# One PSUM bank for all rounds of a Strassen-like first layer, and a bank of its own for the low-rank sums

**Profile.** One profiled execution on the slowest core, in us unless ns is written; L12 is line 12 of the kernel. 1 busy time (PEld: TensorE's weight loads), 2 busy tenths in 40 slices (PEclk: granted clock), 3 DMA queues, 4 the chain that ended last, 5 costly groups with the idle time before them and its releaser, 6 DMA issues.

```text
span 1324.3 us, 25209 instructions
## 1 busy us (share of the span) xinstructions
PE 1296.7 (98%) x9792; PEld 1161.9 (88%) x9792; DVE 691.7 (52%) x1213; ACT 556.4 (42%) x1147; POOL 251.8 (19%) x333
## 2 busy tenths in 40 slices
PE   6999999999999999999999999999999999999998
PEld 4898899888988997899889889998989999999997
DVE  7759246824863455755545644543643443434434
ACT  4533333423333435655545545444633333333332
POOL 5412111210221145500000000003920111001110
PEclk9999999999999999999999999999999999999999
DMA  9224302420431149444455435327623553245521
GB/s 317 65 74 127 121 1 73 129 88 2 112 97 44 42 134 312 157 176 175 136 191 203 152 132 191 140 82 276 235 83 156 207 207 121 102 192 207 196 90 49
DMA packets 107537, 185.20 MB, mean 140 GB/s; under 512 B 46432, under 2 KB 54752, under 8 KB 107168
## 3 DMA queue, kind: packets, MB, share of 16 engines
q1 hardware_dynamic: 96624, 148.19, 33.2%
q0 software_dynamic: 10800, 35.40, 7.1%
HBM read 112.77 MB, written 70.78 MB: 139 GB/s over the span
## 4 chain that ended last, share of the span: by engine, by line
PE 91%; DVE 4%; ACT 1%; DMA 1%; issue 1%; POOL 1%; SPq 0%; DVEq 0%; ACTq 0%
PE ps L1212 20%; PE ps L1213 19%; PE ps L1214 19%; PE ps L1394 9%; PE ps L1393 9%; PE ps L1392 9%; PE ps L1254 1%; PE ps L1229 1%; DMA qk_in<-in_qkv 1%; PE ps L1239 1%; PE ps L1383 1%; PE ps L1371 1%; POOL c1w L724 1%; PE ps L1314 1%; PE ps L1356 1%
## 5 line engine op out<-in xcount | busy, mean ns | idle before, releaser
L1392 PE MATMUL ps<-u_items,c1w 128*128 128x256 f32 x848 | 240.4, 283 | 1.2 <-POOL c1w L724 1.2
L1394 PE MATMUL ps<-u_items,c1w 128*128 128x256 f32 x848 | 240.4, 284 | 0.0
L1393 PE MATMUL ps<-u_items,c1w 128*128 128x256 f32 x848 | 240.3, 283 | 0.0
L1212 PE MATMUL ps<-c,hid 128*128 128x512 f32 x576 | 228.9, 397 | 0.0
L1213 PE MATMUL ps<-c,hid 128*128 128x512 f32 x576 | 227.2, 394 | 0.0
L1214 PE MATMUL ps<-c,hid 128*128 128x512 f32 x576 | 224.5, 390 | 0.0
L1147 DVE TENSOR_TENSOR prods<-prods 128x512 f32<-128x512 f32 x72 | 52.3, 727 | 266.5 <-ACT prods L957 266.5
L1392 PEld LDWEIGHTS ps<-u_items,c1w 128*128 128x128 f32 x848 | 162.2, 191 | 11.7 <-POOL c1w L724 1.6
L1393 PEld LDWEIGHTS ps<-u_items,c1w 128*128 128x128 f32 x848 | 162.2, 191 | 9.2
L1394 PEld LDWEIGHTS ps<-u_items,c1w 128*128 128x128 f32 x848 | 162.2, 191 | 0.0
L1214 PEld LDWEIGHTS ps<-c,hid 128*128 128x128 f32 x576 | 108.3, 188 | 24.9
(11 more groups left out here) (145 smaller groups left out, 2789.8 us busy)
## 6 DMA issues: line engine op xcount, KB each, us to landing
items_d<-u_items SPq DMA_DIRECT2D x63, 512.0 KB, 3.5
u_items<-items_d SPq DMA_DIRECT2D x43, 512.0 KB, 9.2
qk_in<-in_qkv SPq DMA_DIRECT2D x36, 512.0 KB, 4.0
late_items<-items_d SPq DMA_DIRECT2D x20, 512.0 KB, 11.7
zx_raw<-x SPq DMA_DIRECT2D x36, 256.0 KB, 3.3
xu<-x SPq DMA_DIRECT2D x36, 256.0 KB, 2.9
u_d<-xu SPq DMA_DIRECT2D x36, 256.0 KB, 3.3
part_d<-o_sb POOLq DMA_DIRECT2D x36, 256.0 KB, 2.7
```

Of the source, the lines that this page charges most:

```text
L1212: nc.tensor.matmul(outs, lh, rh, start=first, stop=False)
L1392: nc.tensor.matmul(o, hi, u[:, 0, c], start=first and c == 0, stop=False, skip_group_check=True)
L1393: nc.tensor.matmul(o, hi, u[:, 1, c], start=False, stop=False, skip_group_check=True)
L1394: last = nc.tensor.matmul(o, lo, u[:, 0, c], start=False, stop=stop and c == 1, skip_group_check=True)
```

**Old kernel.**

| | before |
|---|---|
| median of three runs | 1324.61 us |
| the profiled execution | 1325.99 us |
| its span | 1324.3 us |
| TensorE matmuls (PE) busy | 1296.7 us (98%) |
| weight loads (PEld) busy | 1161.9 us (88%) |
| VectorE busy | 691.7 us (52%) |
| ScalarE busy | 556.4 us (42%) |
| GpSimd busy | 251.8 us (19%) |
| granted TensorE clock | 0.999 |

**Task.**

```python
def _moe2_ref(x, U, V, w_ch1, w_ch2):       # x: (8, 576, 512), U: (576, 32), V: (32, 576)
    xt = x.transpose(0, 2, 1)
    h = xt @ U @ V
    u = x + h.transpose(0, 2, 1)
    ch = np.maximum(u @ w_ch1, 0.0) @ w_ch2  # w_ch1: (512, 2048), w_ch2: (2048, 512)
    return (u + ch).astype(np.float32)
```

**Change tried.** All four rounds go to bank 4 in the order r1, r2, r3, r4, and each waits for the eviction of the round before it. The low-rank sums get bank 5, and wait there only for VectorE's addition of the sum before; the turns keep bank 6. The items are renumbered and made in the order in which the rounds now want them. ScalarE evicts in the same order; VectorE's first additions (`uu`) wait for two evictions instead of three, and `cc` for three, with the third now being r3's.

```diff
-B11, T2, T3, B22, B21, T1, T4 = range(ITEMS)
+B11, T2, B21, T1, T3, B22, T4 = range(ITEMS)
...
-        at("r3", "turn_u", t)
+        at("r2", "turn_u", t)
...
-    for place in ("r1", "a", "r3", "b", "r2", "c", "r4", "d"):
+    for place in ("r1", "a", "r2", "b", "r3", "c", "r4", "d"):
...
-            extra[2] += [("item", (nxt, T3)), ("item", (nxt, B22)), ("item", (nxt, B21))]
-            extra[3].append(("item", (nxt, T1)))
+            extra[2] += [("item", (nxt, B21)), ("item", (nxt, T1))]
+            extra[3] += [("item", (nxt, T3)), ("item", (nxt, B22))]
...
-        for n, step in enumerate(("e1", "e3", "e2", "e4")):
+        for n, step in enumerate(("e1", "e2", "e3", "e4")):
...
                     elif step == "e3":
-                        act.wait_ge(round_done, 4 * a + 2)
+                        act.wait_ge(round_done, 4 * a + 3)
...
-                        nc.scalar.copy(prods[:, 4:6], ps[:, 5].rearrange("p (e n) -> p e n", e=2)).then_inc(evicted, 1)
+                        nc.scalar.copy(prods[:, 4:6], ps[:, 4].rearrange("p (e n) -> p e n", e=2)).then_inc(evicted, 1)
                     elif step == "e2":
-                        act.wait_ge(round_done, 4 * a + 3)
+                        act.wait_ge(round_done, 4 * a + 2)
...
-                bank = 4 + t % 2 if t < 4 else 6
+                bank = 4 + t % 2 if t < 4 else 5
...
                     if step == "uu":
-                        dve.wait_ge(evicted, 4 * a + 3)
+                        dve.wait_ge(evicted, 4 * a + 2)
...
                     elif step == "cc":
                         dve.wait_ge(uu_done, a + 1)
+                        dve.wait_ge(evicted, 4 * a + 3)
...
                 if n >= 4:
-                    bank = 6
-                    pe.wait_ge(turned_out, n)
+                    bank = 5
+                    pe.wait_ge(u_ready, n)
...
                         if k:
-                            pe.wait_ge(evicted, 4 * k - 1)
+                            pe.wait_ge(evicted, 4 * k)
...
-                    elif step == "r3":
-                        if k:
-                            pe.wait_ge(evicted, 4 * k)
-                        item_ready(b, T3)
-                        product(k, b, 0, 5, S3, T3, True, True)
-                        item_ready(b, B22)
-                        product(k, b, 1, 5, S4, B22, False, True).then_inc(round_done, 1)
                     elif step == "r2":
                         pe.wait_ge(evicted, 4 * k + 1)
...
+                    elif step == "r3":
+                        pe.wait_ge(evicted, 4 * k + 2)
+                        item_ready(b, T3)
+                        product(k, b, 0, 4, S3, T3, True, True)
+                        item_ready(b, B22)
+                        product(k, b, 1, 4, S4, B22, False, True).then_inc(round_done, 1)
                     elif step == "r4":
-                        pe.wait_ge(evicted, 4 * k + 2)
+                        pe.wait_ge(evicted, 4 * k + 3)
                         item_ready(b, T4)
-                        product(k, b, 0, 5, A22, T4, False, True).then_inc(round_done, 1)
+                        product(k, b, 0, 4, A22, T4, False, True).then_inc(round_done, 1)
```

More of the change, by code:

```diff
@@ L263, in dve_slot @@
             before += [("item", (nxt, T2)), ("combine", (nxt, 3))]
-            after += [("item", (nxt, T3)), ("item", (nxt, B22)), ("item", (nxt, B21)), ("item", (nxt, T1))]
+            after += [("item", (nxt, B21)), ("item", (nxt, T1)), ("item", (nxt, T3)), ("item", (nxt, B22))]
     if z:
@@ L618, in _ @@
                 if s == 0:
-                    for e in range(T3, ITEMS):
+                    for e in range(B21, ITEMS):
                         store_item(b, e)
@@ L910, in item_step @@
                 elif b >= 1:
-                    act.wait_ge(round_done, 16 * b - 4 + {T3: 2, B22: 2, T1: 3, T4: 4}[e])
+                    act.wait_ge(round_done, 16 * b - 4 + {T1: 2, T3: 3, B22: 3, T4: 4}[e])
                     act.wait_ge(item_stored[e], 16 * b)
@@ L937, in slot @@
                     elif step == "h11":
-                        act.wait_ge(evicted, 4 * a + 3)
+                        act.wait_ge(evicted, 4 * a + 2)
                         if a >= 1:
@@ L961, in slot @@
                             act.wait_ge(l21_done, a)
-                        nc.scalar.copy(prods[:, 6], ps[:, 5, 0:NW]).then_inc(evicted, 1)
+                        nc.scalar.copy(prods[:, 6], ps[:, 4, 0:NW]).then_inc(evicted, 1)
                     elif step == "turn_u":
@@ L994, in _ @@
             last.then_inc(lr_rounded, 1)
-            for e in (T2, T3, B22, B21, T1):
+            for e in (T2, B21, T1, T3, B22):
                 item_step(0, e)
@@ L1199, in _ @@
             run(PAIRS - 1, None, last_pair_steps())
-            for e in (T2, T3, B22, B21, T1):
-                if e == T3:
+            for e in (T2, B21, T1, T3, B22):
+                if e == B21:
                     combine(0, 3)
```

**Effect.** About level: a run takes 0.35% more time than it did.

| | before | after |
|---|---|---|
| median | 1324.61 us (7 runs) | 1329.42 us (7 runs, 1327.51 to 1330.15) |
| ratio | | 1.0035, 95% interval 1.0024 to 1.0047 |
| the profiled execution | 1325.99 us | 1327.51 us |
| its span | 1324.3 us | 1325.8 us |
| granted TensorE clock | 0.999 | 1.000 |

The kernel became slower by 4.8 us. The two profiled executions lie only 1.5 us apart, because the one of before is a long one of its kind and the one of after the shortest of its kind; the experiments show why.

What follows compares the result with a forecast made beforehand. TensorE was taken to bound the last two thirds of the run. New waits of 2.8 + 2 + 5, less 1.4 (low-rank wait gone) and 2 (earlier VectorE sums), gave about +6.4 us: 1331.0 us, range 1326.0 to 1339.0.

Steps and rivals of the forecast that it cites:

- Direction and mechanism: Slower, chance 0.76: a round must wait until the round just before it is copied out of the same bank.
- Slots where ScalarE is on time lose nothing: In a quiet slot ScalarE's copy is done at 979.02, 0.6 us ahead of the next round; no loss expected.
- The third slot, forecast 2.8 us: First eviction ends at 549.06, while the next round started at 546.29: about 2.8 us of new TensorE wait.
- The change of weights, forecast 2 us: ScalarE idles 3.19 us for GpSimd's addition, then casts weights; the late second eviction costs about 2 us.
- Other slots, forecast 5 us: First slot, without chunks to hide an eviction, and some five slots with weight casts ahead of one: 5 us allowed.
- the term of which the forecast expected 2 us: VectorE gets its first sums a round earlier, which should return about 2 us of the lateness.

**Why the prediction was right, and which of its terms were not.**

The forecast was 1331.0 us, 6.4 us slower than before; the kernel took 1329.42 us, 4.8 us slower. Direction and mechanism were right. The sum came near partly because errors cancelled.

**The main cause** is the lost distance: a round now waits until ScalarE has copied the round just before it out of the bank. The second round adds to what the first left there, and in the new order only one chunk of the second layer, six matmuls 0.23 us apart, lies between the two; before, a whole round and a second chunk lay there as well. ScalarE is late with that copy in the first three of the 72 slots, where its queue holds casts of items and weights, and TensorE now stands still for it: 3.5 us in three waits, 2.05 us of them in the third slot, which grew by 2.18 us. With the new order alone, rounds three and four back in a bank of their own and the low-rank sums back beside the turns, those waits stay (3.8 us). The single bank adds waits of the same kind, for the fourth copy of the slot before and, at the change of weights, for the second copy: with the low-rank sums beside the turns in both, one bank takes 2.2 us more in the slots of the traces than two. The order alone took 1329.64 us (four runs), about as long as the whole change, but its loss is another one: 2.2 of its 4.3 us by slots lie in 28 slots where the low-rank sum waits for the turned tile, and that wait the changed kernel has lost. The Trainium skill, "PSUM — Partial Sum Buffer", section "PSUM bank collisions raise a hardware error", says that a matmul must not write a bank while another engine reads it in the same partitions; so within one bank the wait can't be dropped, only hidden. No run here shows such a collision, since all keep the waits.

**A second part is the clock.** In one execution of the changed kernel the granted clock fell from 1.00 to 0.50, the 1.2 GHz level, at the end of the 2.04 us for which TensorE stood still in the third slot, and stayed there until about 550 us: products 0.21 us apart instead of 0.12, and a slot of 15.29 us instead of 13.79. In another execution with the same wait it did not fall. That most executions pay it is inferred: eight of 13 had a mean clock of 0.999 or less and took 1329.20 us or more, the other five took 1328.89 or less. With the wait filled by matmuls that nobody reads, nine of eleven kept a mean clock of 1.000 and the median was 1328.19 us. The prediction said nothing of this. It is worth 1.5 us in the one trace that shows it, and 1.2 to 1.7 us of the 4.8 by the medians, whose intervals overlap. That the clock falls with rest agrees with the Trainium skill, "TensorE: Matmul & The Clock Gate", section "What's actually happening", by which a gate passes half of the pulses when the array has been little used; the 0.50 of the trace is that level. Why the same rest left it alone in another execution stays open.

**Slots where ScalarE is on time lose nothing: right.** The copy takes 0.59 us and the chunk covers it; the last 34 slots take 359.04 us before and after, 10.56 us each.

**The third slot, forecast 2.8 us: the wait is 2.05 us.** The first eviction itself came earlier than before: ScalarE waited 2.14 us for VectorE's sum ahead of it, not 2.74.

**The change of weights, forecast 2 us: 0.7 us of wait, 1.1 us over six slots** (1.0 and 1.6 us in the other trace of the changed kernel). The forecast took the lateness of the copy as fixed, but GpSimd's addition held ScalarE for 1.84 us (2.2 in the other trace) and not 3.0 to 3.2 as in the two traces of before. GpSimd itself sits idle until the DMA of the weights has landed; in the two traces of the changed kernel its addition begins 1.9 and 2.1 us behind the start of the slot, in those of before 3.4 and 3.6 us. The row of the changed kernel:

```profile
914.77 0.73 POOL L713 TENSOR_TENSOR c1w_raw<-c1w_raw 128x256 f32<-128x256 f32 x1 [7.25 <-DMA c1w_raw<-in_w_c]
```

**Other slots, forecast 5 us: far too much.** The first slot got 0.55 us shorter, not longer: its new waits (0.94 and 0.24 us, for the first and third copies) are less than the waits for VectorE's sum and for the turned tile that went (0.72 and 0.86 us). The second lost 0.67 us: its first round, with no chunk ahead of it, stands 0.51 us until the fourth copy of the first slot is done, its second round 0.52 us for the first copy, and a wait of 0.94 us for the turned tile went. The three slots behind the change of weights lost next to nothing (0.05 us): their first evictions are no longer late, because ScalarE waits 0.5 to 0.7 us for VectorE there instead of 1.0 to 2.7. That comes from the term of which the forecast expected 2 us. VectorE starts its first sums a round earlier, and over the last stage ScalarE waits for its sum of the slot before, L931, 50.7 us instead of 76.0. ScalarE's waits from 480 us on (total, times, longest), before and then after:

```profile
ACT hid L931 <- DVE prods L1154: 76.0, 72, 4.4
```

```profile
ACT hid L931 <- DVE prods L1155: 50.7, 72, 2.1
```

**Two terms were missing.** The kernel before waited 1.2 us for GpSimd's weights in the fourth slot; TensorE now comes 2 us later and GpSimd is done 2.2 us earlier (at 552.30 instead of 554.54 us), which returns 1.35 us. And the 28 slots after the fourth lost 1.05 us in steps of 0.1 to 0.4 us that stand in no list of waits. A wait counts there only beyond the modelled end of the matmul before it; a fourth copy that comes 0.3 us late shows as a wider step between two starts (0.51 us instead of 0.23 in the tenth slot).

From a run of the kernel before at the full clock (1324.75 us) to one of the changed kernel at the full clock (1327.51 us) the slots add up to -0.55 + 0.67 + 2.18 - 1.35 + 1.05 + 1.12 = +3.1 us (the times differ by 2.8, since the stages ahead of the slots took 0.35 us less). A clock that falls in the third slot adds 1.5 us, which makes 4.6 us; measured were 4.8 and 4.3 us in two series.

**The two halves of the change pull against each other.** With all rounds in one bank but the low-rank sums still beside the turns, the kernel takes 1332.37 us; the bank of their own returns 3.3 us of that. One bank for four rounds costs about 2.7 us more than two banks in the same order (four runs each; 2.2 us by the slots of their traces), so freeing the bank just about paid for itself. It paid that much only because of the new order: with it, a low-rank sum beside the turns waits for the turned tile in the 28 slots too (2.2 to 2.4 us in all), and in the order of before no such wider step stands there.

**What to carry to other kernels.**

The distance between a matmul group and the next that needs its bank is slack for the copy; when an order is made more natural, find the slots where the copying engine is late, not those where it is on time, because lateness that cost nothing before becomes a wait. Look at what stands ahead of the copy in its engine's queue and at what that waits for in turn: moving one cast moved the wait and took only part of it away. Compare slots as well as totals: two kernels of the same length here lost their time in different places. And price a new wait of about 2 us on TensorE with what the clock may take behind it, here another 1.5 us in one of two traces.

**What was not expected of the hardware.**

- The same rest of TensorE, 2.04 and 2.05 us, halved the clock in one execution and not in another, and rests of 1.55 to 1.86 us at the same place left it at 1.00 in three traces of other runs. In the kernel before, two waits of 0.72 and 0.86 us with four transposes between them were followed by half the clock in one execution (525 to 529 us) and not in the other.
- From the end of ScalarE's copy (546.44 + 0.58 us) to the start of the waiting matmul (547.07) it is 0.05 us. But the second matmul behind that wait starts 0.22 us after the first (547.29), where it is 0.12 us in a running row; so the wait costs 0.1 us more than its own length.
- VectorE's sum of 128x256 took 0.41 to 0.43 us in the 68 slots where GpSimd did nothing beside it, and 0.46 to 0.60 us in the four where GpSimd was adding; with the casts moved it took 0.96 us once, beside a GpSimd addition, and in the kernel before 0.95 to 0.96 us in four slots.
